# Mixture of experts on one core: own buffers for two pairs' extra weight sums, a resident first pair in tile 1, and another order of copies and loads

## The edit

Pairs 0 and 1 no longer go through `raw_dn` and `turned_sums` a second time in periods 17 and 21. Both raw blocks are loaded at pair 28 into a buffer of their own; their sums are made in periods 28 and 30, split and written in periods 29 and 31. Tile 1 starts with pair 30, which is still in `w_pair[0]` (the same place as `w_block`), and goes round from there: 30, 31, 0, 1, ... The five loads of tile 1's first block are gone. The store of the first 768 rows of the output moves from step 6 to step 28. In period 0, ScalarE's splits of pair 2 come after the copies, VectorE takes the gate and the first half of the dense result first and does the rests of pair 2 later; in period 1 it takes the gate before the rests of pair 3.

```diff
-LATE_TURNS = {17: 0, 21: 1}
-TURN_ORDER = [m for k in range(2, ALL_PAIRS) for m in ([k, LATE_TURNS[k + 1]] if k + 1 in LATE_TURNS else [k])]
-DN_ORDER = [0, 1] + TURN_ORDER
+RESIDENT = ALL_PAIRS - 2
+LATE_PAIRS = 2
+LATE_MIX, LATE_SPLIT = (28, 30), (29, 31)
...
+        late_parts = placed("late_parts", at_x1 + 12 * KB, [P, 4, 2, HALF], F32R)
+        late_sums = placed("late_sums", at_x1 + 20 * KB, [P, 4, HALF])
+        late_raw = placed("late_raw", at_x1 + 24 * KB, [P, LATE_PAIRS, 2, D])
...
+        def pair_at(n):
+
+            return (n + RESIDENT) % ALL_PAIRS
...
+            def load_late(k):
+
+                sp.wait_ge(combined, 2 * SUMS)
+                sp.dma_start(late_raw[:, k], w2_pairs[k // PAIRS, :, k % PAIRS].rearrange("s p f -> p s f")).then_inc(
+                    late_loaded[k], 16)
...
             def load_block(n, group):
 
-                k, first_, last_ = n % ALL_PAIRS, BLOCK_LOADS[group][0], BLOCK_LOADS[group][-1]
-                if n == 0:
-                    sp.wait_ge(product_done, PRODUCTS * (FIRST - 1))
-                    sp.wait_ge(pair_out[(FIRST - 2) % RINGS], 16 * ((FIRST - 2) // RINGS + 1))
-                else:
-                    sp.wait_ge(product_done, PRODUCTS * (FIRST + n - 1) + last_ + 1)
+                k, first_, last_ = pair_at(n), BLOCK_LOADS[group][0], BLOCK_LOADS[group][-1]
+                sp.wait_ge(product_done, PRODUCTS * (FIRST + n - 1) + last_ + 1)
...
             def load_stages(n, group):
 
+                m = pair_at(2 * n) // 2
                 if n == 0:
-                    sp.wait_ge(turn_out, 16 * ALL_PAIRS)
+                    sp.wait_ge(turn_out, 16 * (ALL_PAIRS - 2))
                     if group in (0, 3):
-                        sp.wait_ge(combined, 2 * SUMS)
+                        sp.wait_ge(late_made, LATE_PAIRS)
...
+                if pair == LATE_MIX[0]:
+                    for n in range(LATE_PAIRS):
+                        load_late(n)
                 if pair == FIRST - 1:
-                    for group in range(len(BLOCK_LOADS)):
-                        load_block(0, group)
-                    load_x(1, 0)
+                    for idx in range(2):
+                        load_x(1, idx)
                 if pair > 2:
-                    put_turn(TURN_ORDER.index(pair - 1))
-                if pair in LATE_TURNS:
-                    load_pair_dn(2 + TURN_ORDER.index(pair))
+                    put_turn(pair - 3)
                 if pair + 1 < ALL_PAIRS:
                     put_pair(pair + 1)
                 else:
-                    for idx in range(1, 4):
+                    for idx in range(2, 5):
                         load_x(1, idx)
                 put_pair_dn(pair)
-                if pair in LATE_TURNS:
-                    put_turn(TURN_ORDER.index(LATE_TURNS[pair]))
+                if pair in LATE_SPLIT:
+                    put_late(LATE_SPLIT.index(pair))
...
-                if step == 6:
+                if step == 4 * PRODUCTS:
                     store_first()
...
+                held = w_block if n > 0 else w_pair[(RESIDENT if n == 0 else g) % RINGS]
...
# ScalarE, period(g)
-                    turn_hi(TURN_ORDER.index(g - 1))
-                if up_due:
+                    turn_hi(g - 3)
+                if g in LATE_SPLIT:
+                    late_hi(LATE_SPLIT.index(g))
+                if up_due and g > 0:
                     pair_up_hi(up_due, 0)
...
                 nc.scalar.activation(u2_or_c21[:, :], a, ACT.Copy).then_inc(u2_made, 1)
+                if g == 0:
+                    pair_up_hi(up_due, 0)
...
                 nc.scalar.activation(c21(0), u2_or_c21[:, :], ACT.Relu).then_inc(block_hi_made, 1)
+                if g == 0:
+                    pair_up_hi(up_due, 1)
...
-                if g in LATE_TURNS:
-                    turn_hi(TURN_ORDER.index(LATE_TURNS[g]))
...
# VectorE, period(g)
+                if g == 0:
+                    take_dense(DENSE - 1, TILES - 1, 0)
+                    take_gate(TILES - 2)
                 if up_due:
                     pair_mix(up_due)
...
-                if up_due:
+                if up_due and g > 0:
                     pair_up_lo(up_due, 0)
                 take(1)
...
-                if g in LATE_TURNS:
-                    turn_mix(TURN_ORDER.index(LATE_TURNS[g]))
+                    turn_lo(g - 3)
+                if g in LATE_MIX:
+                    late_mix(LATE_MIX.index(g))
+                if g in LATE_SPLIT:
+                    late_lo(LATE_SPLIT.index(g))
                 take(2)
-                if g == 0:
-                    take_dense(DENSE - 1, TILES - 1, 0)
-                    take_gate(TILES - 2)
                 if g == 1:
                     fold_lo(2, 5)
                     fold_mix(2, 6)
+                    take_gate(TILES - 1)
...
-                if g == 1:
-                    take_gate(TILES - 1)
                 if g == 0:
-                    pair_up_lo(up_due, 1)
+                    pair_up_lo(up_due, 0)
...
                 if g == 0:
+                    pair_up_lo(up_due, 1)
                     fold_lo(2, 2)
...
-                if g in LATE_TURNS:
-                    turn_lo(TURN_ORDER.index(LATE_TURNS[g]))
                 if g >= 2:
-                    turn_mix(TURN_ORDER.index(g))
+                    turn_mix(g - 2)
```

More of the change, by code:

```diff
@@ L283, in gated_mixture @@
         turn_out = sem("turn_out")
+        late_loaded = [sem(f"late_loaded_{n}") for n in range(LATE_PAIRS)]
+        late_1_made = sem("late_1_made")
+        late_2_made = sem("late_2_made")
+        late_made = sem("late_made")
+        late_hi_made = sem("late_hi_made")
+        late_ready = sem("late_ready")
+        late_out = sem("late_out")
         pair_out = [sem(f"pair_out_{n}") for n in range(RINGS)]
@@ L356, in load_pair_dn @@
             def load_pair_dn(n):
-                k = DN_ORDER[n]
                 if n == 0:
@@ L364, in load_pair_dn, with put_late @@
                     sp.wait_ge(turn_made, n - 2)
-                sp.dma_start(raw_dn[:, :, :], w2_pairs[k // PAIRS, :, k % PAIRS].rearrange("s p f -> p s f")).then_inc(
+                sp.dma_start(raw_dn[:, :, :], w2_pairs[n // PAIRS, :, n % PAIRS].rearrange("s p f -> p s f")).then_inc(
                     pair_dn_loaded, 16)
+            def load_late(k):
+                sp.wait_ge(combined, 2 * SUMS)
+                sp.dma_start(late_raw[:, k], w2_pairs[k // PAIRS, :, k % PAIRS].rearrange("s p f -> p s f")).then_inc(
+                    late_loaded[k], 16)
+            def put_late(k):
+                sp.wait_ge(late_ready, k + 1)
+                sp.dma_start(stages_out[k // 2, :, k % 2, 3:PRODUCTS].rearrange("p j n -> p (j n)"),
+                             late_parts[:, :, :, :].rearrange("p j x n -> p (j x n)").bitcast(F32)).then_inc(late_out, 16)
             def put_pair(k):
@@ L383, in put_turn @@
             def put_turn(m):
-                k = TURN_ORDER[m]
+                k = m + 2
                 sp.wait_ge(turn_ready, m + 1)
@@ L390, in load_block @@
             def load_block(n, group):
-                k, first_, last_ = n % ALL_PAIRS, BLOCK_LOADS[group][0], BLOCK_LOADS[group][-1]
-                if n == 0:
-                    sp.wait_ge(product_done, PRODUCTS * (FIRST - 1))
-                    sp.wait_ge(pair_out[(FIRST - 2) % RINGS], 16 * ((FIRST - 2) // RINGS + 1))
-                else:
-                    sp.wait_ge(product_done, PRODUCTS * (FIRST + n - 1) + last_ + 1)
+                k, first_, last_ = pair_at(n), BLOCK_LOADS[group][0], BLOCK_LOADS[group][-1]
+                sp.wait_ge(product_done, PRODUCTS * (FIRST + n - 1) + last_ + 1)
+                if n == 1:
+                    sp.wait_ge(pair_out[RESIDENT % RINGS], 16 * (RESIDENT // RINGS + 1))
                 if n < ALL_PAIRS:
@@ L400, in load_block @@
                 w = WEIGHT_OF[first_]
-                sp.dma_start(w_block[:, first_:last_ + 1].rearrange("p w x n -> p (w x n)").bitcast(F32),
+                sp.dma_start(w_block[:, w:w + last_ - first_ + 1].rearrange("p w x n -> p (w x n)").bitcast(F32),
                              blocks_out[k, :, w:w + last_ - first_ + 1].rearrange("p w n -> p (w n)")).then_inc(
@@ L405, in load_stages @@
             def load_stages(n, group):
+                m = pair_at(2 * n) // 2
                 if n == 0:
-                    sp.wait_ge(turn_out, 16 * ALL_PAIRS)
+                    sp.wait_ge(turn_out, 16 * (ALL_PAIRS - 2))
                     if group in (0, 3):
-                        sp.wait_ge(combined, 2 * SUMS)
+                        sp.wait_ge(late_made, LATE_PAIRS)
                 else:
                     sp.wait_ge(stage_done, taken_no(n - 1, max(STAGE_LOADS[group]), 2))
+                if n == 1:
+                    sp.wait_ge(late_out, 16 * LATE_PAIRS)
                 if n < HALVES:
-                    for k in (2 * n, 2 * n + 1):
+                    for k in (2 * m, 2 * m + 1):
```

(64 more changed lines are left out.)

## What the kernel has to compute

```python
def _moe_ref(x, w_in, w_out, s, b):
    h = x @ w_in
    r = np.maximum(h, 0.0)
    g = s * (r * r) + b
    return (g @ w_out).astype(np.float32)

def _moe2_ref(x, w_gate, w1, w2):      # 2304 tokens, D 512, 8 experts, F 1024
    logits = x @ w_gate
    logits = logits - logits.max()
    P = np.exp(logits)
    for _ in range(8):
        P /= P.sum(1, keepdims=True) + 1e-09
        P /= P.sum(0, keepdims=True) + 1e-09
        P *= N / E
    out = np.zeros((N, D), dtype=np.float32)
    for e in range(E):
        h = np.maximum(x @ w1[e], 0.0)
        ye = h @ w2[e]
        out += P[:, e:e + 1] * ye
    return out
```

## Where the time went without the edit

| | before |
|---|---|
| device time, median of 3 (lowest, highest) | 1967.84 us (1965.48, 1968.59) |
| profiled execution, its time | 1972.84 us |
| profiled execution, its span | 1971.1 us |
| TensorE matmul busy | 1934.1 us (98%) |
| VectorE busy | 1401.3 us (71%) |
| ScalarE busy | 801.6 us (41%) |
| DMA | 449.46 MB, mean 228 GB/s |
| mean granted TensorE clock | 0.995 |

### Its profile

How to read it: one execution, slowest core, us unless ns; L and a number is a source line. 1 busy time by engine, 2 the same in 40 slices (tenths; PEclk the granted TensorE clock), 3 DMA queues, 4 the chain that set the end, 5 groups by cost and what they waited for, 6 DMA issues and landing times.

```text
span 1971.1 us, 34177 instructions
## 1 busy us (share of the span) xinstructions
PE 1934.1 (98%) x12829; PEld 1855.1 (94%) x12829; DVE 1401.3 (71%) x2733; ACT 801.6 (41%) x1520; POOL 0.8 (0%) x7
## 2 busy tenths in 40 slices
PE   6999999999999999999999999999999999999999
PEld 6999999999788888888889999999999999999999
DVE  5555454456688877877767777777777777777777
ACT  4433343344444444444434344344344344344342
POOL 0000000000000000000000000000000000000000
PEclk8999999999999999999999999999999999999999
DMA  5212120046777777878798777777789777777775
GB/s 182 64 50 66 38 86 1 33 160 238 281 293 292 288 304 305 308 303 312 302 379 281 254 245 250 251 246 251 252 301 333 254 242 252 254 243 250 254 242 181
DMA packets 134291, 449.46 MB, mean 228 GB/s; under 512 B 12528, under 2 KB 12528, under 8 KB 125936
## 3 DMA queue, kind: packets, MB, share of 16 engines
q1 hardware_dynamic: 134128, 447.28, 63.5%
HBM read 308.56 MB, written 138.67 MB: 227 GB/s over the span
## 4 chain that ended last, share of the span: by engine, by line
PE 89%; DVE 5%; DMA 3%; issue 1%; ACT 1%; SPq 0%; DVEq 0%; ACTq 0%
PE ps L827 33%; PE ps L985 24%; PE ps L863 12%; PE ps L718 10%; PE ps L736 9%; DMA w_block<-blocks_out 2%; PE ps L678 1%; PE ps L657 1%; DMA raw_dn<-in_w 1%; PE ps L664 0%; DVE w_dn_pairs L1470 0%; PE ps L756 0%; DVE relu L1602 0%; DVE hid_lo L1655 0%; DMA raw_up<-in_w 0%
## 5 line engine op out<-in xcount | busy, mean ns | idle before, releaser
L985 PE MATMUL ps<-w_stages,h 128*128 128x256 f32 x4032 | 549.3, 281 | 1.1 <-DVE x_or_acc L1830 1.1
L985 PEld LDWEIGHTS ps<-w_stages,h 128*128 128x128 f32 x4032 | 532.5, 189 | 1.2 <-DVE h L1761 1.2
L1830 DVE SCALAR_TENSOR_TENSOR x_or_acc<-ps,gate,x_or_acc 128x256 f32<-128x256 f32 x648 | 299.4, 480 | 30.9 <-PE ps L985 30.9
L827 PE MATMUL ps<-xe,w_block 128*128 128x384 f32 x1536 | 308.6, 336 | 0.7 <-DMA w_block<-blocks_out 0.7
L827 PEld LDWEIGHTS ps<-xe,w_block 128*128 128x128 f32 x1536 | 257.7, 188 | 1.5 <-issue 0.8
L863 PE MATMUL ps<-w_dn_pairs,hid_hi 128*128 128x512 f32 x768 | 241.5, 395 | 7.3 <-DVE hid_lo L1655 5.0
L827 PE MATMUL ps<-xf,w_block 128*128 128x384 f32 x1152 | 232.2, 336 | 4.8 <-DMA w_block<-blocks_out 4.7
L827 PEld LDWEIGHTS ps<-xf,w_block 128*128 128x128 f32 x1152 | 193.0, 188 | 6.7 <-issue 6.6
L1761 DVE TENSOR_TENSOR h<-s,h 128x384 fp32r<-128x384 f32 x256 | 141.5, 553 | 74.0 <-ACT h L1262 74.0
L863 PEld LDWEIGHTS ps<-w_dn_pairs,hid_hi 128*128 128x128 f32 x768 | 141.3, 189 | 26.9 <-DVE w_dn_pairs L1470 5.6
L863 PE MATMUL ps<-w_dn_pairs,hid_lo 128*128 128x512 f32 x384 | 153.3, 399 | 0.0
(11 more groups left out here) (153 smaller groups left out, 2510.2 us busy)
## 6 DMA issues: line engine op xcount, KB each, us to landing
w_stages<-stages_out SPq DMA_DIRECT2D x96, 1024.0 KB, 6.8
w_block<-blocks_out SPq DMA_DIRECT2D x128, 512.0 KB, 3.7
blocks_out<-w_pair SPq DMA_DIRECT2D x32, 1792.0 KB, 7.4
w_block<-blocks_out SPq DMA_DIRECT2D x192, 256.0 KB, 5.8
stages_out<-turned_parts SPq DMA_DIRECT2D x32, 1024.0 KB, 5.0
stages_out<-w_dn_pairs SPq DMA_DIRECT2D x32, 768.0 KB, 5.4
raw_dn<-in_w SPq DMA_DIRECT2D x34, 512.0 KB, 3.7
raw_up<-in_w SPq DMA_DIRECT2D x32, 512.0 KB, 3.7
```

The costliest lines, as they stand in the source:

```text
L827: last = nc.tensor.matmul(bank, weights[:, c * P:(c + 1) * P], x_of(idx)[:, x, c * TILE:(c + 1) * TILE], start=(begins and c == 0 and m == ...
L985: last = nc.tensor.matmul(ps[:, at, 0:HALF], h[(2 * n + r) % RINGS][:, j, x, tokens], w_stage(j)[:, r, w, :], start=(j in (S1, A11, A12) a ...
L1830: nc.vector.scalar_tensor_tensor(out=dst, in0=ps[:, at, 0:HALF], scalar=scale, in1=dst, op0=ALU.mult, op1=ALU.add).then_inc(stage_taken, 1)
```

## Measured

Run time stayed within half a per cent, down by 0.45%.

| | before | after |
|---|---|---|
| device time, median (lowest, highest), 7 runs each | 1968.59 us (1964.46, 1973.45) | 1959.62 us (1956.69, 1963.23) |
| ratio after / before, 95% interval | | 0.9955 [0.9942, 0.9968] |
| span of the profiled execution | 1971.1 us | 1955.9 us |

The change makes the kernel 0.45% faster, 9.0 us by the medians. A second measurement of the same changed kernel gave 1961.51 us against 1970.68 us, ratio 0.9949 [0.9929, 0.9968].

The account below looks back on a forecast made before the run. The prediction took the kernel to be bound by TensorE, busy 1934.1 of 1971.1 us. Its terms, 5.0 + 3.0 + 3.5 - 3.0 = 8.5 us off 1967.84, gave 1959.3 us, range 1954.5 to 1965.0.

Parts of the forecast that it names:

- The seam: Between tiles 0 and 1: pair 30 used in place and the store moved away return 3.5 of 4.8 us.
- The order of periods 0 and 1: Start of the mixture: splits behind copies and an earlier gate return 3 of 4.4 us of TensorE waits.
- Pairs 17 and 21: Tile 0: without extra sums through the one raw buffer, two TensorE waits on hidden rests vanish, gaining 5.0 us.
- the detour: Tile 0, periods 17 and 21: extra sums of pairs 0 and 1 borrowing the raw buffer; removal gains 5.0 us.
- Periods 28 to 31: Tile 0: late raw block and four sums delay c21 and c22, costing 2.5 us, plus 0.5 us in periods 29 to 31.
- The way to the other side: Late loads behind raw_up stall VectorE through periods 28 to 30, costing 12 us or more; near 1972 us; chance slower 0.04.

## Review

### Why the prediction was right in its sum and wrong in its terms

The forecast was 1959.3 us by four terms, 5.0 + 3.0 + 3.5 - 3.0 us, and 1959.62 us was measured. The main cause of the gain is the order of work at the start of the mixture: applied alone to the kernel before, it took the time from 1970.68 to 1965.49 us (ratio 0.9975 [0.9961, 0.9989]), and undone in the changed kernel it brought the time back to 1967.7 us (0.9991 [0.9978, 1.0004] of before). The seam adds to it: with the five loads and the early store put back the kernel took 1963.8 us, 4.2 us more. That the buffers of their own for the sums of pairs 0 and 1 gain anything is not shown. Step by step, each kernel with one part more than the one above it:

| kernel | first product to last product's start, us | ratio to before |
|---|---|---|
| before | 1483.4 | |
| new order | 1476.5 | 0.9975 [0.9961, 0.9989] |
| and new seam | 1472.4 | 0.9962 [0.9949, 0.9975] |
| and late sums: the changed kernel, measured twice | 1472.8, 1472.8 | 0.9955 [0.9942, 0.9968], 0.9949 [0.9929, 0.9968] |
| and one late load issued earlier | 1468.8 | 0.9950 [0.9934, 0.9966] |

**The order of periods 0 and 1, forecast 3.0 us, was half its size.** From the first product to VectorE's addition for c11 in period 1 it brought 6.0 us applied to the kernel before, and its undoing cost 5.7 us in the changed one. The mechanism was as forecast. Before, in period 0, ScalarE reached the copy of the second product (L1218) only after it had waited for the raw block and split it (L1093):

```profile
492.80 0.84 ACT L1093 ACTIVATE w_pair<-raw_up 128x768 fp32r<-128x768 f32 x1 [5.23 <-DMA raw_up<-in_w]
493.55 0.47 ACT L1218 ACTIVATE p_or_c<-ps 128x384 f32<-128x384 f32 x1
```

After, the copy (now L1255) stands first and the split (now L1121) later:

```profile
484.58 0.49 ACT L1255 ACTIVATE p_or_c<-ps 128x384 f32<-128x384 f32 x1 [1.59 <-PE ps L855]
...
487.81 0.85 ACT L1121 ACTIVATE w_pair<-raw_up 128x768 fp32r<-128x768 f32 x1 [0.65 <-DMA raw_up<-in_w]
```

So a copy that TensorE needs no longer stands behind a transfer that nobody needs yet. More of the gain, 3.5 of 6.0 us, lies in period 1, which fell from 20.8 to 17.3 us. There VectorE took the gate (L1564) behind a split of 1.22 us, and TensorE waited for it:

```profile
515.05 1.22 DVE L1470 TENSOR_TENSOR w_dn_pairs<-raw_dn,w_dn_pairs 128x1024 fp32r<-128x1024 f32 x1
516.18 0.20 DVE L1564 TENSOR_REDUCE gate<-ps 128x24 f32<-128x48 f32 x1
516.44 1.20 PE L863 MATMUL ps<-w_dn_pairs,hid_hi 128*128 128x512 f32 x2 [1.97 <-DVE gate L1564]
```

After, it takes the gate (now L1624) 3 us before that split (now L1509), and TensorE does not wait for it:

```profile
505.35 0.20 DVE L1624 TENSOR_REDUCE gate<-ps 128x24 f32<-128x48 f32 x1
...
508.27 1.22 DVE L1509 TENSOR_TENSOR w_dn_pairs<-raw_dn,w_dn_pairs 128x1024 fp32r<-128x1024 f32 x1
```

No run moved the copies or the gate alone. What was mis-sized is the price of the waits: I counted 3 of 4.4 us of idle time, while nearly all of it went (0.7 us is left in the changed kernel), and the wait of 2.0 us for the gate had also cost clock. In the kernel before, the stretch behind that wait reads (us, TensorE busy, instructions, clock, DMA share, GB/s):

```profile
516.00:520.00 4.00, 3.56 (x9) 0.57 0.98 416
```

A clock of 0.57 over 4 us is close to 1.7 us of work undone, (1 - 0.57) x 4.

**Pairs 17 and 21, forecast 5.0 us, gave 8.5 us.** The forecast took off the two waits, 5.0 us, for the low parts of the hidden values that VectorE makes, and nothing else. It left out a 1.0 us wait for a ScalarE copy in the same stretch, which makes period 22 longer, and the clock, which makes period 18 longer: from 780 to 784 us, behind a wait of 2.06 us, it was

```profile
780.00:784.00 4.00, 4.00 (x15) 0.66 0.50 201
```

which is another 1.4 us. About 1 us of the 8.5 is not assigned. With the detour put back in the changed kernel the four periods took 70.3 us instead of 62.0.

**Periods 28 to 31, forecast to cost 3.0 us, cost 4.6 us.** The step was right: the raw block of pair 0, now loaded at pair 28, is issued behind raw_up's load, VectorE waited 3.38 us for it, c21 came late, and TensorE waited 1.86 us for it and some tenths more. With that one load issued ahead of raw_up's, the waits vanished and the two periods fell from 35.9 to 31.8 us, so 4.1 of the 4.6 us were the landing. The size missed the clock again. Behind the wait TensorE ran from 938 to 946 us at

```profile
938.00:946.00 8.00, 7.38 (x29) 0.79 0.82 345
```

or 1.7 us lost, (1 - 0.79) x 8.

**The seam, forecast 3.5 us, gave 4.1 to 4.5 us, and a put that the forecast left out took 3 us of it back.** The forecast used pair 30 where it lies and moved the store away. In the two profiled executions the part from the end of tile 0 on is only 0.8 us shorter all the same, and from there to the same step of VectorE in tile 1 it is 164.0 us before and 162.8 us after. In the kernel with the new seam but without the late sums it is 159.8 us. With the old seam put back in the changed kernel it is 166.9 us. The difference of 3.0 us belongs to the late sums and not to the seam: the parts of pair 1's sums, 1 MB, are put out at the end of tile 0, in a stretch where the DMA share is 1.0 already:

```profile
988.34 0.42 SPq L391 DMA_DIRECT2D stages_out<-late_parts  x1
```

In the changed kernel TensorE then waited 0.74 and 1.85 us for weight blocks, and the clock fell behind the second (0.57 from 1018 to 1022 us, 1.7 us of work); without the late sums it waited 0.60 and 0.81 us and the clock stayed at 1.00. That makes 1.2 + 1.7 = 2.9 us. That this put is the cause is read from these rows; no run moved it alone. The sum counted the late sums at 3.0 us in periods 28 to 31 and at nothing here. From 1002 to 1022 us the changed kernel still moved 366 to 425 GB/s, and the kernel before 352 to 429 GB/s from 1003 to 1043 us, so some waits for weight blocks stay in either.

**The sum held because errors offset each other.** By the traces the terms are 6.0 + 8.5 + 4.2 - 4.6 - 3.0 = 11.1 us (4.2 is 164.0 - 159.8), and from first to last product the whole change gave 10.6 us, 2.1 us more than the 8.5 us of the forecast: the order and the detour brought 6.5 us more than forecast, the seam 0.7 us more, periods 28 and 29 cost 1.6 us more, the put at the seam 3.0 us that nobody counted, and 0.5 us is lost elsewhere. The 9.0 and 9.2 us by the medians of the two measurements have intervals that hold 10.6 us (the first is 6.3 to 11.4 us). Moving the sums of pairs 0 and 1, forecast to gain 5.0 - 3.0 = 2.0 us, gained nothing between first and last product (1472.4 us without it, 1472.8 us with it), and 2.7 us by the medians, whose intervals overlap. The forecast was near for the right reasons in kind, while its closeness of 0.3 us is luck; it was also reckoned from 1967.84 us, the median of three runs, where seven gave 1968.59 us. The way to the other side, a stall that goes on into periods 29 and 30 and costs 12 us, did not happen: period 29 took 15.8 and 15.1 us in the two profiled executions of the changed kernel, period 30 took 15.6 us in both.

### What to carry to other kernels

In each engine's program, put what TensorE waits for next ahead of work that first needs a transfer; a split for two periods later must not stand in front of a copy for the next product. Price a wait of TensorE of about 2 us by the length of the period around it, against an undisturbed period, not by the idle time alone: here each such wait cost up to 1.7 us more in clock. Work that is moved takes its transfers along: ask what each load and each put will run into at its new place, here 3.4 us of standing still for a load and 3 us at the seam for a put. Take gains from steps between the same instruction in successive periods, and from several executions, for two spans alone differed by 4.5 us where the code was the same.

### What the runs showed of the hardware

The clock did not fall behind every wait of TensorE. It fell to half speed for some microseconds behind waits of 1.86 and 2.28 us in period 28 of the changed kernel (0.50 from 940 to 942 us and from 944 to 946 us in its two executions) and of 2.06 us in the kernel before (0.50 from 780 to 782 us). It read 0.52 from 518 to 520 us behind the 2.0 us for the gate, and 0.57 to 0.58 behind the one of 1.85 us between the tiles. It stayed at 1.00 behind waits of 2.98, 2.14 and 1.98 us in the kernel before. So the same idle time costs either itself or nearly twice itself, and which of the two is not decided by its length. The two levels are 2.4 and 1.2 GHz. Readings between them are stretches that hold some of each: in windows of half a microsecond the clock below was 0.50 throughout from 940 to 943 us and 1.00 from 943.5 us on.

```profile
940.00:942.00 2.00, 1.68 (x6) 0.50 1.00 423
942.00:944.00 2.00, 2.00 (x7) 0.70 0.94 392
944.00:946.00 2.00, 2.00 (x12) 1.00 0.30 123
```

The Trainium skill, page "TensorE: Matmul & The Clock Gate", section "HAM oscillation — how this bites in real kernels", tells of a matmul loop that falls back to half rate while it waits for transfers, so that the work behind each wait starts cold. The traces here agree for some of the waits: behind the one of 1.86 us stand six or seven matmuls in 2 us, against twelve at full speed. Behind others, the one of 2.98 us among them, the clock stayed at 1.00, so the trace does not bear it out for every wait.

The start of the kernel scatters by itself. In eight profiled executions the clock from 20 to 40 us was granted between 0.73 and 0.91, and the first product of the mixture began anywhere from 479.9 to 486.5 us; the two executions with 0.91 were the two earliest, at 479.9 and 481.8 us. This scatter of up to 6.6 us lies before the changed code; between the fastest and the slowest of the seven runs of the changed kernel are 6.5 us.
